# Moving the first unit's stores, one rounding step and the last block's output in a fused attention and MoE kernel

### Which function is being tuned?

```python
def _attn_ref(q, k, v, alpha):          # (4, 8, 768, 48)
    state = np.zeros((B, H, D, D), dtype=np.float32)
    for t in range(S):
        state = alpha[:, :, t, :, None] * state + np.einsum('bhd,bhe->bhde', k[:, :, t], v[:, :, t])
        y[:, :, t] = np.einsum('bhd,bhde->bhe', q[:, :, t], state)
    return y

def _moe_ref(x, w_in, w_out):           # x 3072 x 384, w_in 384 x 2048
    h = x @ w_in
    g = h * (1.0 / (1.0 + np.exp(-1.702 * h)))
    return g @ w_out

def _moe2_ref(x, w_in, w_out):
    h = x @ w_in
    return (h - np.tanh(h)) @ w_out

def reference(...):
    x = attn_out.transpose(0, 2, 1, 3).reshape(B * S, H * D)
    return _moe2_ref(_moe_ref(x, ...), ...)
```

### Which lines change?

On the SP queue the loads of unit 2's alpha, q and k move behind the store of unit 0's y and the load of block 0's x, and the two loads of the identity move behind unit 1's q and k. The rounding of block 2's x moves from behind period 11 of block 1 to behind period 13. In the last period of the last block the products with the high half of g start as soon as that half is there, and they are ordered by block of 128 output channels; each channel block is copied out and stored by itself, the last one in two halves by batch on two queues.

```diff
-X_AT = {1: 11, 3: 12}
+X_AT = {1: 13, 3: 12}
...
+        def out_tokens(T, z0, z1):
+
+            bb, third = divmod(T - L1B, CHUNKS * 2 * C // TB)
+            t0 = third * TB // 2
+            return outT.rearrange("c (b t) -> c b t", t=SEQ)[:, 2 * bb + z0:2 * bb + z1, t0:t0 + TB // 2]
+
+        def half_of(m, z):
+
+            return (O[:, m, z * TB // 2:(z + 1) * TB // 2].rearrange("p (u t) -> p u t", t=C),
+                    pO[m][:].rearrange("p (u z t) -> p u z t", z=2, t=C)[:, :, z, :])
+
+        def store_third(eng, m, z0, z1):
+
+            eng.dma_start(out_tokens(ALLB - 1, z0, z1)[m * P:(m + 1) * P, :, :],
+                          O[:, m, z0 * TB // 2:z1 * TB // 2].rearrange("p (z t) -> p z t", z=z1 - z0)
+                          ).then_inc(out_stored, 16)
...
             load_v(0)
             load_alpha(1)
+            load_qk(1)
             for hd in range(2):
                 sp.dma_start(IDN[head_rows(hd), :], ident[hd * D:(hd + 1) * D, hd * D:(hd + 1) * D]
                              ).then_inc(consts_loaded, 16)
-            load_qk(1)
             load_v(1)
-            load_alpha(2)
             stored = 0
             for U in range(1, UNITS + 1):
-                if U + 1 < UNITS:
+                if 1 < U < UNITS - 1:
                     load_qk(U + 1)
                 sp.wait_ge(y_copied, 2 * U)
                 store_y(sp, U - 1, (0,) if U == 1 else U2)
                 for T in range(L1B):
                     if last_unit(T) == U - 1:
                         load_x(T)
+                if U == 1:
+                    load_alpha(2)
+                    load_qk(2)
                 if U + 1 < UNITS:
                     load_v(U + 1)
...
+                if T == ALLB - 1:
+                    break
                 sp.wait_ge(o_copied, KC * (T + 1))
...
-            sp.wait_ge(out_stored, 32 * L2B)
+            for m in range(KC - 1):
+                sp.wait_ge(last_copied[m], 1)
+                store_third(sp, m, 0, 2)
+            sp.wait_ge(last_copied[2], 1)
+            store_third(sp, KC - 1, 0, 1)
+            sp.wait_ge(out_stored, 32 * (L2B + 1))
...
+            def last_down():
+
+                N = ALLB * NF - 1
+                c, hi, lo = columns(N), slice_of(1, 0, NF - 1), slice_of(1, 1, NF - 1)
+
+                def product(m, wt, g, stop=False):
+                    return nc.tensor.matmul(pO[m][:], wt[:, m * P:(m + 1) * P], g[:, c], start=False, stop=stop)
+
+                pe.wait_ge(gh_done, N - L1P + 1)
+                for m in range(2):
+                    product(m, hi, GH)
+                    product(m, lo, GH)
+                pe.wait_ge(gl_done, N - L1P + 1)
+                for m in range(2):
+                    product(m, hi, GL, True).then_inc(o_last, 1)
+                product(2, hi, GH)
+                product(2, lo, GH)
+                product(2, hi, GL, True).then_inc(o_last, 1)
...
-                else:
+                elif N < ALLB * NF - 1:
                     down(N)
+                else:
+                    last_down()
...
-            act.wait_ge(o_done, ALLB * NF)
-            for m in (0, 2):
-                copy_block(ALLB - 1, m)
+            act.wait_ge(out_stored, 32 * (L2B - 1))
+            act.wait_ge(o_last, 1)
+            nc.scalar.activation(by_batch(O[:, 0, :]), pO[0][:].rearrange("p (u z t) -> p u z t", z=2, t=C), ACT.Copy
+                                 ).then_inc(last_copied[0], 1)
+            act.wait_ge(o_last, KC)
+            nc.scalar.activation(*half_of(KC - 1, 0), ACT.Copy).then_inc(last_copied[2], 1)
+            nc.scalar.activation(*half_of(KC - 1, 1), ACT.Copy).then_inc(last_copied[3], 1)
+            act.wait_ge(last_copied[3], 1)
+            store_third(act, KC - 1, 1, 2)
...
-            copy_block(ALLB - 1)
+            dve.wait_ge(out_stored, 32 * (L2B - 1))
+            dve.wait_ge(o_last, 2)
+            nc.vector.tensor_copy(by_batch(O[:, 1, :]), pO[1][:].rearrange("p (u z t) -> p u z t", z=2, t=C)
+                                  ).then_inc(last_copied[1], 1)
```

More of the change, by code:

```diff
@@ L280, in build @@
         gh_done, gl_done, o_done = sem("gh_done"), sem("gl_done"), sem("o_done")
+        o_last, last_copied = sem("o_last"), [sem(f"last_copied{n}") for n in range(4)]
         o_copied, o_stored, out_stored = sem("o_copied"), sem("o_stored"), sem("out_stored")
@@ L470, in _ @@
                     load_x(T + 1)
+                if T == ALLB - 1:
+                    break
                 sp.wait_ge(o_copied, KC * (T + 1))
-                bb, third = divmod(T - L1B, CHUNKS * 2 * C // TB)
                 for z in range(2):
-                    t0 = (2 * bb + z) * SEQ + third * TB // 2
-                    sp.dma_start(outT[:, t0:t0 + TB // 2].rearrange("(m p) t -> p m t", p=P),
+                    sp.dma_start(out_tokens(T, z, z + 1)[:, 0, :].rearrange("(m p) t -> p m t", p=P),
                                  O[:, :, z * TB // 2:(z + 1) * TB // 2]).then_inc(out_stored, 16)
-            sp.wait_ge(out_stored, 32 * L2B)
+            for m in range(KC - 1):
[4 more added lines that the diff above has]
+            sp.wait_ge(out_stored, 32 * (L2B + 1))
         @block.gpsimd
@@ L760, in _ @@
                         visit(VISITS[N])
+                elif N < ALLB * NF - 1:
+                    down(N)
                 else:
-                    down(N)
+                    last_down()
         @block.scalar
```

### What does the profiler show before the change?

The page is one execution under the profiler, slowest core; times in us unless marked ns, Lnnn a source line. Parts: engine busy times, 40 slices in busy tenths (PEclk is TensorE's granted clock), DMA queues, the critical chain, the costliest instruction groups (busy, mean ns, idle before and its releaser), DMA issues.

```text
span 988.3 us, 22169 instructions
## 1 busy us (share of the span) xinstructions
PE 954.0 (97%) x9312; PEld 823.5 (83%) x9312; DVE 535.0 (54%) x1349; ACT 333.4 (34%) x682; POOL 275.9 (28%) x314
## 2 busy tenths in 40 slices
PE   3698999999999999999999999999999999999997
PEld 3598999999999988888888888888888888888885
DVE  7679887778878867775421213434334333343332
ACT  1342233332332332323234544333233332333332
POOL 2554564646555554544000542000000000000000
PEclk9999999999999999999999999999999999999999
DMA  8633242333422422421023332020020010100100
GB/s 217 187 74 80 47 98 52 78 70 68 100 63 59 119 46 54 113 53 18 11 70 104 97 96 88 1 64 1 1 64 1 4 62 1 64 1 0 33 1 33
DMA packets 136501, 59.08 MB, mean 60 GB/s; under 512 B 114256, under 2 KB 131792, under 8 KB 136400
## 3 DMA queue, kind: packets, MB, share of 16 engines
q1 hardware_dynamic: 132672, 54.11, 21.9%
q10 hardware_dynamic: 3728, 3.54, 1.1%
HBM read 43.47 MB, written 14.16 MB: 58 GB/s over the span
## 4 chain that ended last, share of the span: by engine, by line
PE 94%; DMA 2%; DVE 2%; issue 1%; ACT 1%; SPq 0%; ACTq 0%; DVEq 0%
PE pX L710 38%; PE pZ L734 26%; PE pX L734 14%; PE pX L589 3%; PE pX L705 2%; PE pZ L616 2%; PE pZ L669 2%; PE pZ L625 2%; PE pZ L575 2%; PE pX L602 1%; PE pZ L660 1%; DMA x_raw<-attn_out 1%; DMA attn_out<-y 1%; DMA r<-q_t 0%; DVE r L1025 0%
## 5 line engine op out<-in xcount | busy, mean ns | idle before, releaser
L710 PE MATMUL pX<-x_hi,w_hi 128*128 128x512 f32 (+2 forms) x624 | 227.9, 365 | 0.7 <-ACT g L845 0.7
L710 PE MATMUL pX<-x_lo,w_hi 128*128 128x512 f32 (+2 forms) x624 | 227.5, 365 | 0.0
L710 PE MATMUL pX<-x_hi,w_lo 128*128 128x512 f32 (+2 forms) x624 | 227.4, 364 | 0.0
L1010 DVE TENSOR_TENSOR g_lo<-g,g_hi 128x512 fp32r<-128x512 f32 (+2 forms) x208 | 135.3, 650 | 159.9 <-ACT g_hi L850 159.8
L1109 DVE TENSOR_TENSOR g<-pX,sg 128x512 f32<-128x512 f32 x96 | 66.4, 691 | 177.6 <-ACT sg L847 177.6
L734 PE MATMUL pZ<-g_hi,w_hi 128*128 128x512 f32 (+2 forms) x416 | 151.8, 365 | 0.0
L734 PE MATMUL pZ<-g_lo,w_hi 128*128 128x512 f32 (+2 forms) x416 | 151.7, 365 | 0.0
L734 PE MATMUL pZ<-g_hi,w_lo 128*128 128x512 f32 (+2 forms) x416 | 151.6, 364 | 0.0
L850 ACT ACTIVATE g_hi<-g 128x512 fp32r<-128x512 f32 (+2 forms) x208 | 121.3, 583 | 78.1 <-DVE g L1109 74.5
L845 ACT ACTIVATE g<-pX 128x512 f32<-128x512 f32 (+3 forms) x144 | 65.7, 456 | 214.5 <-PE pX L710 179.1
L710 PEld LDWEIGHTS pX<-x_hi,w_hi 128*128 128x128 f32 x624 | 117.6, 188 | 17.8 <-ACT g L845 1.1
(11 more groups left out here) (75 smaller groups left out, 1114.1 us busy)
## 6 DMA issues: line engine op xcount, KB each, us to landing
v<-v_l SPq DMA_DIRECT2D x96, 48.0 KB, 2.4
x_raw<-hidden SPq DMA_DIRECT2D x6, 768.0 KB, 5.8
out_t<-o SPq DMA_DIRECT2D x12, 384.0 KB, 3.5
attn_out<-y SPq DMA_DIRECT2D x94, 48.0 KB, 1.9
alpha<-a_t SPq DMA_DIRECT2D x24, 128.0 KB, 3.0
r<-q_t SPq DMA_DIRECT2D x24, 128.0 KB, 3.0
k<-k_t SPq DMA_DIRECT2D x24, 128.0 KB, 3.0
w_raw<-w_in SPq DMA_DIRECT2D x16, 192.0 KB, 2.4
```

Of the source, the lines that this page charges most:

```text
L710: last = nc.tensor.matmul(pH(N)[:, 0:w], win(wp, f, m), XS[T % 2][xp][:, m, 0:w], start=(n == 0), stop=(n == len(terms) - 1))
L1010: nc.vector.tensor_tensor(GL[:, columns(N)], g_raw(N), GH[:, columns(N)].bitcast(F32), ALU.subtract).then_inc(gl_done, 1)
```

### How fast was the old version?

| what | before |
|---|---|
| time, median of 3 runs | 990.16 us (988.91 to 993.03) |
| the profiled execution: time, span | 990.11 us, 988.3 us |
| TensorE granted clock, mean of the span | 0.997 of full speed |
| PE (TensorE matmul) busy | 954.0 us, 97% |
| DVE (VectorE) busy | 535.0 us, 54% |
| ACT (ScalarE) busy | 333.4 us, 34% |
| POOL (GpSimd) busy | 275.9 us, 28% |
| stores of y from ScalarE's queue, issue to landing, median | 4.2 us |
| loads of x of 192 KB (128 tokens), issue to landing, median | 2.5 us |
| stores of the output of 384 KB, issue to landing, median | 3.5 us |
| VectorE's copies of the first states | 25.45 to 26.06 us |
| VectorE's and GpSimd's waits ahead of item 2's scores | 5.43 and 7.29 us |
| ScalarE's wait for x, ahead of the rounding of block 2's inputs | 4.00 us, to 97.03 us |

### What was predicted before the run?

TensorE was taken to bound the kernel, busy 954.0 of 988.3 us, so only its idle time and the last transfer could shrink. The terms 4.0 + 3.4 + 2.1 = 9.5 us came off 990.2: 980.7 us, range 978.0 to 984.5.

### Faster or slower?

Faster: a run takes 0.92% less time than it did.

The changed kernel takes 982.89 us (median of 6 runs, 982.34 to 983.63) where the kernel before takes 991.42 us (988.91 to 993.98) in the runs beside it. The ratio is 0.9908, interval 0.9893 to 0.9923: 9.1 us less, with 7.6 to 10.6 in the interval.

The account below looks back on a forecast made before the run.

Parts of the forecast that it names:

- First unit: Ahead of the first up product: y's stores and the load of x go out earlier, so it starts 4.0 us sooner.
- No cost from unit 2's later inputs: Before unit 1's scores: unit 2's alpha, q and k come 3 to 4 us later, but TensorE sees none of it.
- The rounding of block 2's inputs: ScalarE's g at block 2: moving the rounding two periods later removes the whole 3.4 us wait for x.
- The end: Last block: high-half products start earlier and pieces are stored as they finish, in smaller last stores; 2.1 us.
- The strongest way to the other side: First visits: late unit 2 inputs make five visits each wait 3.0 us, giving 995.7 us; slower had chance 0.02.

### Why was the prediction right, and which of its terms was off?

**The sum.** The change was predicted to take 9.5 us off 990.2, to 980.7 us. It took 9.1 us off (interval 7.6 to 10.6): 991.42 to 982.89 us. That is 2.2 us above the time predicted, of which 1.2 us are the kernel before, which took 991.42 and not 990.2 in these runs. In a second set of runs the change took 11.6 us off (9.4 to 13.7). The main cause is that TensorE, which is busy for 97% of the span, lost two stretches in which it waited, and the last transfer left earlier. The largest part is the wait at block 2's inputs with the half clock behind it, which the later rounding removed. Kernels with one part of the change alone were run beside the kernel before, with one trace of each, and the full change was run and traced a second time. Run alone, the moved rounding gave 4.7 us (3.3 to 6.0), the first unit's order of stores and loads 3.6 us (2.0 to 5.1), and the last block by channel block 2.1 us (0.7 to 3.5); together 10.4. By the traces the three terms come to 4.8, 3.5 and 2.0 us, 10.3 in all, where 3.4, 4.0 and 2.1 were predicted. So that 9.5 came this near to the 9.1 of the first runs is in part luck: one term was 1.4 us too small and one 0.5 us too large, and both sums lie inside the interval.

**First unit, predicted 4.0 us.** The step said that y is ready at 20.6 but its store sits in the SP queue behind unit 2's loads, and that without them the stores land near 25.1 and the first up product starts near 27.7 instead of 31.69. The load of x left at 25.21, and the product started at 27.75, 27.93 and 28.32 in the three traces with the new order, against 31.18 to 31.69 in the three with the old one: 3.5 us by the means (31.45 and 28.00). With this part alone the time fell by 3.6 us. The mechanism was right and the size 0.5 us too large: from the issue of y's stores to the load of x took 4.9 to 5.4 us, where 4.5 had been counted, and in the trace of before y's first store left at 20.62, later than the 20.29 and 20.37 of the two other traces with the old order.

**No cost from unit 2's later inputs, predicted.** Alpha, q and k of unit 2 left 3.8 us later (alpha at 25.70 instead of 21.91). TensorE's list of waits up to 60 us has the same entries before and after, but for the shorter wait for x, and with the first unit's order alone the lead over the kernel before was still 4.46 us at 87 us. The step holds, as far as TensorE's waits show it.

**The rounding of block 2's inputs, predicted 3.4 us: here a term was mis-sized.** The step took the whole gain from one wait of 3.4 us, in which ScalarE stood in the rounding while x was on its way and TensorE lacked its g. All of it did go. But behind that wait the granted clock was 0.50 for about 3 us, and the six matmuls of an up product took 1.49 us, against 0.83 at full clock. From the g of period 26 (in block 1) to the g of period 32 (the first of block 2) the three kernels with the early rounding took 15.94, 16.26 and 16.55 us, and the three with the late one 11.48, 11.48 and 11.47: 4.8 us by the means. Their waits were 2.6, 3.1 and 3.4 us long, so that 1.7 to 1.9 us of each difference stand behind the wait. The term should have been the wait and the half clock behind it, and the rows for the second stood in the profile of before. By the Trainium skill, "TensorE: Matmul & The Clock Gate", HAM oscillation, a wait of the array for a transfer can bring its clock down so that the work behind the wait starts slow; the trace agrees with it at 99 to 103 us.

**The end, predicted 2.1 us.** The step took 0.8 us from starting with the products that need only the high half of g, and the rest from earlier and smaller last stores. From the last low half of g to the end it took 8.34 to 8.36 us with the old end and 6.28 to 6.39 us with the new one, 2.0 us. The term was right.

**The strongest way to the other side,** that unit 2's late inputs make five visits each wait 3.0 us for VectorE, did not happen: one wait of that kind (3.0 us) stands in the list of TensorE's waits before and after.

**What the first pair of traces would have misled to.** In it the first product came 3.94 us earlier, and by period 26 only 1.28 us were left. Read as a cost of unit 2's late inputs, that would be wrong: no wait of TensorE accounts for it. By the durations of equal matmuls TensorE ran at half speed until 41 us in the trace of before and until 44 us in that of the change. With the old order of loads, in a kernel that differs only later, the half speed lasted until 49 us, and with the new order alone only until 35 us. So the gain that one pair of executions shows for the first part can be well off its mean, and only the runs together show 3.6 us.

### What carries over to other kernels?

A wait of the engine that bounds the kernel costs more than its own length where the clock falls behind it: read the granted clock and the durations of the same matmul after the wait, and add that to the term; here a wait of 3.4 us was worth 5.07 us in the pair of traces. A store that a later load waits for belongs in its queue ahead of loads that are not needed yet. And where one pair of traces shows a gain shrinking with no wait to account for it, compare the durations of equal instructions and take a second trace before looking for a cause in the change.

### What did the runs show of the hardware?

At its first matmuls TensorE ran this kernel at half speed: a group of sixteen took 1.34 us at 7.84 in the trace of before, and 0.78 us in its equal at 87.94. Full speed came, to last until block 2 at least, 7.5 to 18 us after the first up product: at 41.4 us in the trace of before, near 49 us with the end alone or the rounding alone changed, at 35.4 us with the first unit's order alone, near 44 us in both traces of the full change. In three of these traces (the end, the rounding, the first unit's order alone) it had reached full speed once already near 15 us, in the attention ahead, and the recorded clock fell to 0.50 again between 18 and 19 us, in a wait of 3.3 us for VectorE. By the Trainium skill, "TensorE: Matmul & The Clock Gate", Part 1, the activity that releases the clock is judged on a grid of its own that does not start with the kernel, so that the transition varies from run to run, by some half a microsecond in the case given there; the runs here agree in that the point varies, but by over 10 us, and what sets it was not measured.

The clock fell behind waits. In the five traces with the early rounding of block 2's inputs (two of them with added products) TensorE waited 2.6 to 3.4 us there, and the granted clock went to 0.50 near the end of the wait or up to some 1 us behind it and stayed there for some 3 us; in the three with the late rounding there was no such wait, and the clock read 1.00. An idle time of 2.58 us ahead of the first up product, behind sixteen added products, was followed by 0.50 as well.

Feeding TensorE ahead of the first up product with products that nobody reads gave nothing in the kernel before (ratio 0.9992, 0.9968 to 1.0015), and the single runs spread more widely, from 984.3 to 994.0 us against 988.0 to 993.6.

In the traces of before and of the full change the granted clock reads 1.00 between 28 and 41 us, while six matmuls take 1.65 us; with the first unit's order alone equal matmuls take 1.65 us at a recorded 0.50. So in that stretch the column did not hold, and the durations did. In all traces it reads 1.00 from the start up to the first fall that it shows, also where the matmuls are slow. The mean clock of an execution is therefore no measure of this stretch: among the 31 runs of the kernel before beside the first experiments, those with a mean of 0.995 to 1.000 took anything from 988.0 to 993.6 us. Among those with a low mean the times follow it: four with 0.981 took 992.2 to 992.7 us and three with 0.985 took 989.7 to 990.3. The Trainium skill, "TensorE: Matmul & The Clock Gate", HAM trace caveats, warns that the recorded events of the clock have been unreliable on trn2.
